# Attention and two mixture layers on one core: on TensorE the turn of step w stands ahead of the bias and scores of step w+3

## What was changed

In TensorE's loop, iteration w now issues prep, turn(w), score(w+3), values(w-1). No instruction is added or removed, and no wait: those of turn (for `s_norm` and `s_pt`) now stand ahead of the matmuls of score(w+3) in TensorE's queue. The other engines' queues are as before.

```diff
                     m, i = w // QT, w % QT
                     if m + 1 < PAIRS and i < ROUNDS:
                         prep(m + 1, i)
+                    turn(w)
                     if w + 3 < UB:
                         score(w + 3)
-                    turn(w)
                     if w == RMS + 4:
                         pe.wait_ge(s_prepA, PAIRS * ROUNDS)
                         rms(pe, 0)
                     if w >= 1:
                         values(w - 1)
```

## What the kernel has to compute

```python
scores = scale * np.matmul(q, k.transpose(0, 1, 3, 2))      # batch 2, heads 8, seq 768, head_dim 64
keep = is_global | is_local                                 # 8 global keys, 96 local ones
dist = np.where(is_global & ~is_local, float(n_local), np.abs(rel))
scores = scores - slopes[:, None, None] * dist              # bias
scores = np.where(keep, scores, -1e9)
a = np.exp(scores - max);  a = a / (sum(a) + 1e-9)
attn = np.matmul(a, v)
# then: RMS norm, gated layer 512 -> 1536 -> 512 on 1536 tokens,
# then: 8 experts, the top 2 of each token, 512 -> 1024 -> 512
```

## The kernel as it stood

| | us |
|---|---|
| median of three runs | 845.22 (843.75 to 845.76) |
| the profiled execution | 850.96, of it 849.1 in the span |
| TensorE busy | 803.9 (95% of the span) |
| attention on TensorE, first prep to last values | 7.63 to 143.5 |
| first matmul of the next layer | 146.80 |

### Profiler output for the unedited kernel

The page is one execution under the profiler, slowest core; times in us unless marked ns, Lnnn a source line. Parts: engine busy times, 40 slices in busy tenths (PEclk is TensorE's granted clock), DMA queues, the critical chain, the costliest instruction groups (busy, mean ns, idle before and its releaser), DMA issues.

```text
span 849.1 us, 11388 instructions
## 1 busy us (share of the span) xinstructions
PE 803.9 (95%) x4058; PEld 634.0 (75%) x4058; DVE 377.9 (45%) x688; ACT 332.1 (39%) x603; POOL 228.9 (27%) x428
## 2 busy tenths in 40 slices
PE   6979996999999999999999979999999999999993
PEld 4646664888778887788888757888888888888882
DVE  5654677454263331633335551445334263544221
ACT  4654773343325123251124541445344254444220
POOL 4444751000000120000500353333333333433330
PEclk9997996999999999999999998999999999999997
DMA  9774710331010000010213461364437264744221
GB/s 197 183 224 97 143 36 28 107 121 47 0 38 13 1 1 1 1 51 0 63 49 100 138 195 35 91 181 142 130 78 192 44 182 127 193 116 98 42 38 17
DMA packets 75809, 75.13 MB, mean 88 GB/s; under 512 B 45742, under 2 KB 53422, under 8 KB 75760
## 3 DMA queue, kind: packets, MB, share of 16 engines
q1 hardware_dynamic: 68352, 61.64, 25.0%
q0 software_dynamic: 7408, 12.88, 8.8%
HBM read 60.22 MB, written 14.28 MB: 88 GB/s over the span
## 4 chain that ended last, share of the span: by engine, by line
PE 86%; issue 3%; DMA 3%; DVE 3%; ACT 1%; SPq 1%; POOL 1%; POOLq 0%; ACTq 0%
PE banks L464 24%; PE banks L953 16%; PE banks L488 11%; PE banks L918 9%; PE banks L933 8%; PE banks L1382 3%; PE banks L1414 3%; PE banks L1394 2%; PE banks L1354 2%; PE banks L1378 1%; PE banks L908 1%; DMA rawk<-in_k_dram 1%; PE banks L929 1%; PE banks L947 1%; PE banks L506 1%
## 5 line engine op out<-in xcount | busy, mean ns | idle before, releaser
L464 PE MATMUL banks<-XN,W_mid 128*128 128x512 f32 x552 | 135.3, 397 | 0.0
L953 PE MATMUL banks<-W_mid,XN 128*128 128x512 f32 x406 | 128.3, 404 | 0.0
L464 PEld LDWEIGHTS banks<-XN,W_mid 128*128 128x128 f32 x552 | 103.6, 188 | 25.5 <-issue 1.0
L366 POOL DMA_INDIRECT slots<-entry,slot_x x24 | 25.0, 1042 | 268.7 <-DVE slot_x L764 262.3
L1026 DVE TENSOR_TENSOR XN<-banks,XN 128x512 fp32r<-128x512 f32 x56 | 38.7, 692 | 121.4 <-ACT XN L987 121.3
L953 PEld LDWEIGHTS banks<-W_mid,XN 128*128 128x128 f32 x406 | 74.4, 188 | 13.5
L464 PE MATMUL banks<-XN,W 128*128 128x512 f32 x288 | 75.0, 418 | 3.3 <-issue 3.3
L953 PE MATMUL banks<-W,XN 128*128 128x512 f32 x240 | 77.1, 392 | 0.0
L984 ACT ACTIVATE act_b<-banks 128x512 f32<-128x512 f32 x56 | 33.5, 599 | 110.1 <-PE banks L918 88.3
L464 PEld LDWEIGHTS banks<-XN,W 128*128 128x128 f32 x288 | 57.8, 202 | 17.4 <-issue 3.5
L1301 POOL TENSOR_TENSOR prob<-prob,rinv 128x512 f32<-128x512 f32 (+1 forms) x48 | 46.6, 970 | 64.3 <-DVE rinv L1558 64.3
(11 more groups left out here) (194 smaller groups left out, 1367.9 us busy)
## 6 DMA issues: line engine op xcount, KB each, us to landing
stage<-in_moe_w_dram SPq DMA_DIRECT2D x64, 512.0 KB
rawq<-in_q_dram SPq DMA_DIRECT2D x16, 192.0 KB, 4.4
rawk<-in_k_dram SPq DMA_DIRECT2D x16, 192.0 KB, 4.9
rawv<-in_v_dram SPq DMA_DIRECT2D x16, 192.0 KB, 3.1
out_dram<-xT SPq DMA_DIRECT2D x1, 3072.0 KB, 11.2
moe_rows<-xT SPq DMA_DIRECT2D x12, 256.0 KB, 2.6
stage<-in_moe_w_gate_dram SPq DMA_DIRECT2D x4, 512.0 KB
stage<-in_moe_w_val_dram SPq DMA_DIRECT2D x4, 512.0 KB
```

Source lines behind the costliest of these rows:

```text
L464: last = nc.tensor.matmul(bank[b0 + n % 2][:], up_weight(kind, hw, k, c), xn[:, hx, k, :], start=(m == 0 and k == 0), stop=(m == 2 and k = ...
L953: last = nc.tensor.matmul(bank[5][:], he[:, hh, k, :], w2_part(e, hw, k), start=(q == 1), stop=(q == 24))
```

## A guess before measuring

TensorE's own instructions were taken to bound attention. Terms 2.16 + 0.38 + 2.68 - 0.2 = 5.0 us, off 845.22, gave 840.2 us; own range 838.4 to 842.4, whole range 837.6 to 845.6.

## Measured

About level: a run takes 0.41% less time than it did.

The changed kernel takes 842.11 us, the median of 18 runs (839.5 to 846.46), against 845.25 for the kernel before (18 runs): the ratio is 0.9959, with a 95% interval of 0.9943 to 0.9975, so 2.1 to 4.8 us faster. The forecast was 5.0, just outside the interval of the first set.

The account below looks back on a forecast made before the run.

Parts of the forecast that it names:

- What bounds the kernel: Nearly all of attention, 20 to 110 us: TensorE's own instructions set the pace, with one 6.4 us wait for k.
- The cost of a turn: TensorE's loop: joining the turn to prep gains 0.16 us, to bias 0.18; scores to values costs one ordinary change.
- Iterations 0 to 12: Ahead of the load of k: 9 iterations with prep gain 0.16 each, 4 without gain 0.18, 2.16 us.
- the turn waits for normalize: Rival in TensorE's loop: late normalize holds up turn and next scores; 847.7 us or more, chance 0.03.
- Iterations 13 to 17: Between 46.3 and 57.8 us: their saving of 0.85 us only lengthens the wait for k and is lost.
- Iterations 18 and 19: Behind the wait for k, at the 1.2 GHz clock: two iterations gain 0.19 each, 0.38 us.
- Iterations 20 to 35: Sixteen iterations at full clock, 10 with prep and 6 without, gain 1.60 + 1.08 = 2.68 us.
- The tail: From iteration 36: earlier gains all arrive, 36 to 38 save nothing, later score(43) and ScalarE's table load give back 0.2 us.
- The signs: Trace marks: iterations about 2.05 and 2.13 us, scores-to-values gap 0.2 to 0.33, k wait ending near 62.0, next layer near 141.8.
- No overlap: Rival between turn and bias: weights load only once transposes finish, so joining gains nothing; 845.2 us, chance 0.17 with another case.
- A dear change: Rival at scores to values: the change costs 0.33 us more, 31 steps lose 5.0 us; 850.2 us, chance 0.05.
- The clock: Rival behind the wait for k: one more iteration at low clock costs 1.8 us; 842.0 us, chance 0.07.

Follow-up runs that it names:

- the reference: The kernel before, with bounds asserted on two values each engine loads per expert; 846.01 us, ratio 0.9985 to the kernel before.
- the second set: Both orders of instructions run again with bounds asserted on loaded expert values: 846.01 us for the order before, 841.18 us for the changed order.
- the pair without zeroing: Both orders, with bounds, leaving out the zeroing of 1408 of the output's 1536 rows: 838.49 us for the order before, 832.89 us for the changed one.
- the first pair: Profiled executions of the kernel before and of the changed kernel, without added bounds; spans 849.1 and 840.2 us.
- the last experiment: Against the kernel before, with bounds: turn goes first in iterations 2 to 35 only, scores first elsewhere; 842.83 us, ratio 0.9948.

## Afterwards

### Why the prediction was right

The time, 842.11, came out 1.9 us above the forecast of 840.2, near the upper end of its own range, 842.4.

- **What bounds the kernel.** Right. TensorE's own instructions set the pace from prep 2 to prep 36, and the iteration shortened by what its row changed.
- **The cost of a turn.** Right to 0.01 us: 0.41 instead of 0.59 without prep, 0.16 less with it. Of the bounds for scores to values, 0.33 less and 0.33 more, neither came; it cost the same 0.63 as scores to turn.
- **Iterations 0 to 12: 2.16.** Prep 2 to prep 12 gave 1.66, and iteration 12 another 0.15, as forecast for eleven iterations. Iterations 0 and 1 were put at 0.32 and gave 0.05 between the two executions with the fast start (17.87 - 13.73 = 4.14 in the reference, 4.09 after) and 0.18 between those with the slow one (5.38 before, 5.20 in the second set). With the fast start turn(1) waited 0.25 for normalize. That is the rival "the turn waits for normalize", at a single place. With the slow start it did not wait, and most of these two iterations ran at the low clock, so what is missing of the 0.32 there is not traced further.
- **Iterations 13 to 17: lost.** Right, shown by the pair without zeroing; 0.64, not 0.85.
- **Iterations 18 and 19: 0.38.** Hidden by the clock in the kernels themselves; in the pair without zeroing they gave 0.32 (4.62 against 4.30 us), at the full clock.
- **Iterations 20 to 35: 2.68.** Prep 20 to prep 24 gave 0.68 between the executions that ran at the full clock there (9.24 in the reference, 8.56 after), as forecast. Prep 24 to prep 36 gave 27.72 - 25.94 = 1.78 where 2.00 was counted. The step that failed is "values(w-1) comes 0.3 us earlier against VectorE's copy, which is there well before it": it looked at the copy and not at out_odd, which stands behind the copy in VectorE's queue and which values(28) also waits for. 0.21 us; 0.03 of it would have been lost anyway, as in iteration 5, and 0.18 is L1556, longer beside GpSimd's L1292, which the forecast did not have.
- **The tail: 0.2 given back.** The table load gave back 0.21, as forecast. But "all that was gained by iteration 35 arrives" was 0.22 too good: prep 36 to prep 39 takes 8.39 instead of 8.17. VectorE's L391 starts as early as it should, 3.82 us after prep 36 in both, and lasts 1.72 us instead of 1.50, since GpSimd's L1292 beside it starts 3.73 us after prep 36 instead of 3.52 (last section).
- **Sum.** By the landmarks 1.66 + 0.15 + 0.05 to 0.18 + 0.32 + 0.68 + 1.78 - 0.43 = 4.2 to 4.3 us, where 5.0 was forecast. The medians of the two sets say 3.1 and 4.8, and their intervals include 4.3. The mechanism was right and the sum 0.7 to 0.8 too large, by three terms of about 0.2 each: turn(1) waits for normalize (with the fast start), and in iteration 29 and at L391 an instruction of VectorE runs longer beside one of GpSimd, which the new order had shifted against each other.
- **The signs.** Iterations of 2.04 us without prep and 2.15 with it, and the gap of 0.33 between scores and values, came as written. The absolute times did not: the wait for k ended at 59.17 and not near 62.0, L420 came 8.6 us earlier in the first pair and 1.2 in the second instead of some 5, and the next layer began at 138.29 and not near 141.8. These carry the start's 2.9 us and the length of the low clock, which differ from one execution to the next.
- **The rivals.** No overlap: wrong, the loads ran over transposes in flight, and turn to bias took 0.41 instead of 0.59. A dear change: wrong, 0.63. The clock: it moves single executions by several us (2.9 at the start of the two profiled ones), with no sign that the order decides it.

### What to carry to other kernels

Count the changes of array division in a TensorE stream that nothing else holds up: here each cost 0.15 to 0.19 us at the full clock, with two transposes between two changes as with four, so groups of one division belong together. Before a move of this kind, list for each waiting instruction every releaser and what stands ahead of it in that engine's queue, the rare ones (an out_odd every fourth step) too. The same saved change at the other end of the iteration gained 0.65 us per pair and still made the kernel slower, because in the last steps the turn then stood behind values and had nothing to run beside.

### What the runs showed that was not expected

Two of VectorE's instructions are longer when GpSimd's L1292 runs beside them. L391 and the GpSimd instruction beside it, before:

```profile
113.30 0.73 POOL L1292 TENSOR_TENSOR W<-early,W 128x256 fp32r<-128x256 f32 x1
...
113.60 1.50 DVE L391 TENSOR_TENSOR early<-early 128x1024 f32<-128x1024 f32 x1 [0.72 <-ACT early L385]
```

After:

```profile
104.45 0.73 POOL L1292 TENSOR_TENSOR W<-early,W 128x256 fp32r<-128x256 f32 x1
104.54 1.72 DVE L391 TENSOR_TENSOR early<-early 128x1024 f32<-128x1024 f32 x1 [0.50 <-ACT early L385]
```

The same line on the same shape takes 1226 ns in the two later token groups, where GpSimd has nothing of the kind beside it. With an overlap of 0.43 us it took 1.50, with 0.64 us 1.72, and in the kernel of the last experiment, with 0.52 us, 1.59. Prep 36 to prep 39 took 8.17, 8.39 and 8.26 us in these three, so it grew by what L391 grew. The small L1556, ahead of the reciprocal, took 0.34 instead of 0.16 us at 85.74 in the changed kernel, where GpSimd's L1292 ran until 86.05, and 0.57 at 83.48, where L1292 ran from 83.30 to 84.03. The reduce, L1551, which reads PSUM, kept its 0.69 us at 85.13 beside the same L1292. Whether an access in common is the reason was not tried apart. The Trainium skill (SBUF — State Buffer, Terms, shared port pair) says that VectorE and GpSimd take a lock held for the full instruction and the loser blocks fully; the lengthening of L391 is 0.15 to 0.16 us less than the overlap, so the traces agree in direction and are close in size.

The wait of matmuls is not the whole of TensorE's waits: the 0.21 us of values(28) and the 0.25 of turn(1) stood only in the weight loads' rows, since the matmul ahead is counted until its end.
